# Second product of the second mixture by seven block products, with the sums of the second weights made in place

## What was changed

All steps but the two of the first unit get new code. Their second product is made of seven block products as well: the hidden columns are split in two halves, the 768 rows in two groups of three tiles, and the output columns in two halves of 256. Each of the seven products (`SECOND`) has three tiles of 128 rows, two 128-row blocks of weights and three partial products, 18 matmuls of 256 columns. VectorE builds the sums of the hidden blocks (five instructions over 768 elements a partition) and reads 21 results of 256 columns into `X`. The low parts of five of the seven hidden operands are made by GpSimd, those of P7 and P2 by VectorE; all high parts by ScalarE. Four slots hold the hidden operands in turn. The sums of both weights are made in place in the raw buffer by VectorE and GpSimd, and the second weights are loaded in two halves of the output columns, each as soon as the half's space is free. The rows are scattered to the output from within GpSimd's loop.

```diff
         raw1, raw2 = raw0[:, 0:4, :], raw0[:, 4:8, :]
+        w2h = over_at("w2h", [P, 7, 2, 256], F32R, SHARED_AT + 4 * 15360)
+        w2l = over_at("w2l", [P, 3, 2, 256], F32R, SHARED_AT + 4 * 18944)
+        t2r = over_at("t2r", [P, 4, 512], F32R, RAW_AT + 4 * 2048)
+        t3r = over_at("t3r", [P, 2, 256], F32R, SMALL_AT)
+        t3f = at(small, 0, (2, 256), "")
+        SLOT_AT = [AREA_AT, AREA_AT + 4 * 1536, AREA_AT + 4 * 3072, SHARED_AT + 4 * TMP_AT]
+        slot_hi = [over_at(f"slot_hi{j}", [P, 2, HT], F32R, SLOT_AT[j]) for j in range(4)]
+        slot_lo = [over_at(f"slot_lo{j}", [P, 2, HT], F32R, SLOT_AT[j] + 4 * 768) for j in range(4)]
+        slot_f = [None] + [at(area, 1536 * j + 768, (2, HT), "") for j in (1, 2)] + [at(shared, TMP_AT + 768, (2, HT), "")]
+        c11 = at(shared, TMP_AT + 1536, (2, HT), "")
+        c21 = at(shared, TMP_AT + 2304, (2, HT), "")
+        c22 = slot_f[1]
         ps = ctx.enter_context(nc.psum_tensor("ps", [P, 8, 512], F32))
...
@@ -516,6 +536,54 @@
+        NEXT = ("P1", "P2", "P6", "P7", "P5", "P4", "P3")
+        SECOND = ("P1", "P7", "P6", "P2", "P5", "P4", "P3")
+        SLOT = {"P1": 0, "P7": 2, "P6": 3, "P2": 0, "P5": 2, "P4": 1, "P3": 3}
+        BLOCK = {"P1": 0, "P2": 1, "P3": 2, "P5": 3, "P7": 4, "P6": 5, "P4": 6}
+        HIGH = {"P1": 1, "P4": 2, "P7": 3, "P6": 4, "P2": 5, "P5": 6, "P3": 7}
+        LOW = {"P1": 1, "P6": 2, "P5": 3, "P4": 4, "P3": 5}
+        FIRST_HIGH = {"P1": 1, "P2": 1, "P6": 2, "P4": 2, "P7": 3, "P3": 4, "P5": 5}
+        FIRST_LOW = {"P1": 1, "P2": 1, "P6": 2, "P4": 2, "P7": 3, "P5": 4, "P3": 5}
+        SECOND_PART = {"P7": 1, "P1": 2, "P2": 2, "P6": 3, "P5": 4, "P4": 5, "P3": 6}
+        SUM_BANK = (2, 6, 7)
+        SIDE_BANK = (3, 4, 5)
...
@@ -740,11 +808,23 @@
                 sp.nop()
+            sp.wait_ge(w1_lo, 4)
+            load_raw1(1)
             for u in range(1, NU):
-                sp.wait_ge(w1_lo, 4 * u)
-                load_raw1(u)
-                sp.wait_ge(w2_lo, 2 * u)
-                load_raw2(u)
+                before = (u - 1) // 2, (u - 1) % 2, 1
+                if u == 1:
+                    sp.wait_ge(w2_lo, 2)
+                else:
+                    sp.wait_ge(w2_lo, second_part(*before[0:2], 6))
+                    sp.wait_ge(m2y, multiplied(*before, 15))
+                sp.dma_start(raw2[:, :, 256:512], m2w2_rows[u // 2][u % 2][:, :, 256:512]).then_inc(raw2_ld, 16)
+                if u > 1:
+                    sp.wait_ge(m2y, multiplied(*before, 18))
+                sp.dma_start(raw2[:, :, 0:256], m2w2_rows[u // 2][u % 2][:, :, 0:256]).then_inc(left_ld, 16)
+                if u + 1 < NU:
+                    sp.wait_ge(w1_lo, 8 if u == 1 else first_part(u // 2, u % 2, 5))
+                    load_raw1(u + 1)
             sp.wait_ge(out_st, 16 * NT)
@@ -896,11 +976,42 @@
-            for b in range(2):
-                for j in range(6):
-                    t = token_tile(b, j)
-                    pool.wait_ge(acc_done, (NU - 1) * NT + 6 * b + j + 1)
+            def low_part(n, name, from_):
+                j = SLOT[name]
+                pool.wait_ge(hd_hi, hi_count(0, 1, n, name))
+                pool.tensor_tensor(slot_lo[j][:, :, :], from_, slot_hi[j][:, :, :].bitcast(F32), ALU.subtract).then_inc(pool_lo, 1)
...
+            for n in range(2 * NU - 2):
+                if n == 2 * NU - 3:
+                    for j in range(6):
+                        scatter_tile(0, j, 21 * n)
+                u, b = n // 2 + 1, n % 2
+                if b == 0:
+                    if u == 1:
+                        pool.wait_ge(prod, 29)
+                    pool.wait_ge(raw2_ld, 16 * u + 16)
+                    pool.tensor_tensor(t3f, raw2[:, 0:2, 256:512], raw2[:, 2:4, 256:512], ALU.subtract).then_inc(t_made, 1)
+                    pool.wait_ge(left_ld, 16 * u)
+                    pool.tensor_tensor(raw2[:, 0:2, 256:512], raw2[:, 0:2, 256:512], raw2[:, 0:2, 0:256], ALU.subtract).then_inc(t_made, 1)
+                    pool.wait_ge(w_sum, 4 * u - 3)
+                    pool.tensor_tensor(raw2[:, 2:4, 0:256], raw2[:, 2:4, 0:256], raw2[:, 0:2, 0:256], ALU.subtract).then_inc(t_made, 1)
+                low_part(n, "P1", c11)
+                pool.wait_ge(s_new, sums(0, 1, n, 4))
+                low_part(n, "P6", slot_f[3])
+                low_part(n, "P5", c21)
+                low_part(n, "P4", c22)
+                low_part(n, "P3", c11)
+                if b and u + 1 < NU:
+                    pool.wait_ge(w_sum, 4 * u)
+                    pool.tensor_tensor(w1f[:, 1, 3, :, :], raw1[:, 2:4, 256:512], raw1[:, 0:2, 0:256], ALU.subtract).then_inc(t_made, 1)
+            for j in (3, 4, 5, 0, 1, 2):
+                k = j % 3
+                scatter_tile(1, LOCAL.index(j), 21 * (2 * NU - 3) + (16 if j >= 3 else 19) + k)
...
@@ -1153,25 +1259,112 @@
+            def later_step(m, half, b, last):
+                more = b and not last
+                for f in range(2):
+                    wait(act, pool_lo, by_new(m, half, b, 5, 0))
+                    act.wait_ge(prod, by_step(m, half, b, 14, 1 + f))
+                    act.activation(c11[:, f, :], ps[:, f, 0:HT], ACT.Copy).then_inc(copied, 1)
+                    if b == 0 and f == 0:
+                        second_high(m, half, "T3")
+                if b == 0:
+                    second_high(m, half, "left")
+                elif more:
+                    act.wait_ge(prod, by_step(m, half, b, 14, 4))
+                    first_high(m, half, "left")
+                act.wait_ge(added, by_step(m, half, b, 6, 2))
+                act.activation(c11, c11, ACT.Relu).then_inc(relus, 1)
+                for f in range(2):
+                    act.wait_ge(prod, by_step(m, half, b, 14, 5 + f))
+                    act.activation(c21[:, f, :], ps[:, f, 0:HT], ACT.Copy).then_inc(copied, 1)
+                    if f == 0:
+                        if b == 0:
+                            second_high(m, half, "T2")
+                        act.wait_ge(relus, by_new(m, half, b, 2, 1))
+                        act.activation(slot_hi[0][:, :, :], c11, ACT.Copy).then_inc(hd_hi, 1)
+                for f in range(2):
+                    act.wait_ge(prod, by_step(m, half, b, 14, 7 + f))
+                    act.activation(c22[:, f, :], ps[:, 4 + f, 0:HT], ACT.Copy).then_inc(copied, 1)
+                if b == 0:
+                    second_high(m, half, "T1")
+                    second_high(m, half, "T4")
+                    second_high(m, half, "B22")
+                act.wait_ge(s_new, sums(m, half, b, 1))
+                act.activation(c22, c22, ACT.Relu).then_inc(relus, 1)
+                act.wait_ge(relus, by_new(m, half, b, 2, 2))
+                act.activation(slot_hi[1][:, :, :], c22, ACT.Copy).then_inc(hd_hi, 1)
+                act.wait_ge(s_new, sums(m, half, b, 2))
+                act.activation(slot_hi[2][:, :, :], slot_f[2], ACT.Copy).then_inc(hd_hi, 1)
+                act.wait_ge(s_new, sums(m, half, b, 3))
+                act.activation(slot_hi[3][:, :, :], slot_f[3], ACT.Copy).then_inc(hd_hi, 1)
+                act.wait_ge(s_new, sums(m, half, b, 4))
+                act.wait_ge(m2y, multiplied(m, half, b, 3))
+                act.activation(slot_hi[0][:, :, :], ps[:, 0:2, 0:HT], ACT.Relu).then_inc(hd_hi, 1)
+                if more:
+                    first_high(m, half, "T24")
+                act.wait_ge(s_new, sums(m, half, b, 5))
+                act.wait_ge(m2y, multiplied(m, half, b, 6))
+                act.activation(slot_hi[2][:, :, :], c21, ACT.Copy).then_inc(hd_hi, 1)
+                if more:
+                    first_high(m, half, "T3")
+                act.wait_ge(m2y, multiplied(m, half, b, 9))
+                act.activation(slot_hi[3][:, :, :], c11, ACT.Copy).then_inc(hd_hi, 1)
+                if more:
+                    first_high(m, half, "B22")
+                    first_high(m, half, "T1")
...
+            def later_unit(m, half, last=False):
+                for b in range(2):
+                    later_step(m, half, b, last)
@@ -1759,45 +1955,180 @@
...
+            def second_t2(m, half):
+                dve.wait_ge(t_made, pool_sums(m, half, 2))
+                dve.wait_ge(w2_lo, second_part(m, half, 2))
+                dve.tensor_tensor(raw2[:, 0:2, 0:256], raw2[:, 2:4, 256:512], raw2[:, 0:2, 256:512], ALU.subtract).then_inc(w_sum, 1)
...
+            def later_step(m, half, b, last):
+                more = b and not last
+                def read(i, k):
+                    dve.wait_ge(m2y, multiplied(m, half, b, 3 * i + k + 1))
+                    ta = LOCAL.index(k)
+                    tb = LOCAL.index(3 + k)
+                    name = SECOND[i]
+                    if name in ("P1", "P2"):
+                        bank, c0, tile, d0 = (SUM_BANK[k], 0, ta, 0) if name == "P1" else (SIDE_BANK[k], 256, ta, 0)
+                    elif name in ("P7", "P4"):
```

(274 more changed lines are left out.)

135 lines of the change are left out of this document (89 added, 46 removed).

## The program it belongs to

```python
def _moe2_ref(x, domain_probs, w1, w2):          # x (1536, 512), w1 (4, 512, 1024), w2 (4, 1024, 512)
    p = domain_probs / (domain_probs.sum(-1, keepdims=True) + 1e-09)
    out = np.zeros((N, D), dtype=np.float32)
    for e in range(E):
        h = np.maximum(x @ w1[e], 0.0)
        out += p[:, e:e + 1] * (h @ w2[e])
    return out.astype(np.float32)
```

## Baseline

| what | before |
|---|---|
| three timed runs, us | 747.89, 747.94, 748.75 (median 747.94) |
| profiled execution, span from first to last instruction, us | 746.8 |
| mean granted TensorE clock in it | 0.998 of full speed |
| TensorE busy, us | 735.7 (99%), 4182 matmuls |
| VectorE busy, us | 462.6 (62%), 923 instructions |
| ScalarE busy, us | 325.8 (44%), 586 instructions |
| GpSimd busy, us | 88.0 (12%), 123 instructions |
| share of the chain that ended last | TensorE 95%, of which `outputs` (L2210) 34% and `products` (L2176) 31% of the span |

### Its profile

How to read it: one execution, slowest core, us unless ns; L and a number is a source line. 1 busy time by engine, 2 the same in 40 slices (tenths; PEclk the granted TensorE clock), 3 DMA queues, 4 the chain that set the end, 5 groups by cost and what they waited for, 6 DMA issues and landing times.

```text
span 746.8 us, 11269 instructions
## 1 busy us (share of the span) xinstructions
PE 735.7 (99%) x4182; PEld 648.2 (87%) x4182; DVE 462.6 (62%) x923; ACT 325.8 (44%) x586; POOL 88.0 (12%) x123
## 2 busy tenths in 40 slices
PE   8999999999999999999999999999999999999996
PEld 4999997688888889989899898998989989889895
DVE  6776776999999876544743752654574275365342
ACT  4666655589888534214221340431432234143130
POOL 4101000217246500000000000000000000000203
PEclk9999999999999999999999999999999999999999
DMA  9879951599996110300110020030011012000102
GB/s 157 171 182 274 255 167 44 210 386 380 372 303 121 49 44 1 113 0 1 57 57 0 10 105 1 1 112 0 0 60 53 0 32 81 0 1 0 56 28 84
DMA packets 85970, 74.12 MB, mean 99 GB/s; under 512 B 52642, under 2 KB 58788, under 8 KB 85924
## 3 DMA queue, kind: packets, MB, share of 16 engines
q1 hardware_dynamic: 81924, 64.97, 28.6%
q0 software_dynamic: 3456, 8.43, 4.2%
q10 hardware_dynamic: 544, 0.13, 0.1%
HBM read 67.19 MB, written 6.33 MB: 98 GB/s over the span
## 4 chain that ended last, share of the span: by engine, by line
PE 95%; DVE 2%; issue 1%; ACT 1%; DMA 0%; POOLq 0%; POOL 0%; DVEq 0%; SPq 0%
PE ps L2210 34%; PE ps L2176 31%; PE ps L2070 12%; PE ps L1869 3%; PE ps L1878 3%; PE ps L1894 3%; PE ps L1893 2%; PE ps L1843 2%; PE ps L1912 1%; PE ps L2043 1%; PE ps L1902 1%; DMA nn_i<-in_n_local 0%; PE ps L2037 0%; PE ps L2197 0%; PE ps L2119 0%
## 5 line engine op out<-in xcount | busy, mean ns | idle before, releaser
L2176 PE MATMUL ps<-xs,w1s 128*128 128x384 f32 x1344 | 237.1, 335 | 0.4 <-DVE xs_f L1711 0.4
L2176 PEld LDWEIGHTS ps<-xs,w1s 128*128 128x128 f32 x1344 | 233.7, 188 | 2.7 <-DVE xs_f L1711 0.7
L2210 PE MATMUL ps<-w2s,h_hi 128*128 128x512 f32 x760 | 234.5, 390 | 0.0
L2210 PEld LDWEIGHTS ps<-w2s,h_hi 128*128 128x128 f32 x760 | 142.2, 188 | 28.9
L2210 PE MATMUL ps<-w2s,h_lo 128*128 128x512 f32 x380 | 148.2, 390 | 0.0
L1760 DVE SCALAR_TENSOR_TENSOR X<-ps,prn,X 128x512 f32<-128x512 f32 x84 | 63.0, 750 | 121.8 <-PE ps L2210 121.3
L1122 ACT ACTIVATE shared<-ps 128x384 f32<-128x384 f32 x94 | 45.2, 488 | 183.3 <-PE ps L2176 183.3
L1728 DVE TENSOR_TENSOR shared<-ps,shared 128x384 f32<-128x384 f32 x96 | 52.2, 556 | 91.4 <-ACT shared L1122 68.1
L2210 PEld LDWEIGHTS ps<-w2s,h_lo 128*128 128x128 f32 x380 | 71.3, 188 | 14.9
L903 POOL DMA_INDIRECT out<-X,dst_i x12 | 11.6, 968 | 477.7 <-DVE X L1760 477.7
L1125 ACT ACTIVATE h_hi<-shared 128x384 fp32r<-128x384 f32 x96 | 49.7, 525 | 36.2 <-DVE shared L1728 36.2
(11 more groups left out here) (200 smaller groups left out, 846.9 us busy)
## 6 DMA issues: line engine op xcount, KB each, us to landing
ring<-in_moe_w SPq DMA_DIRECT2D x24, 1024.0 KB, 15.6
raw<-in_moe_w SPq DMA_DIRECT2D x16, 1024.0 KB, 5.0
shared<-in_moe_w SPq DMA_DIRECT2D x8, 1024.0 KB, 15.1
X<-in_v SPq DMA_DIRECT2D x16, 192.0 KB, 2.8
ys_d<-X SPq DMA_DIRECT2D x8, 384.0 KB, 3.3
X<-in_k SPq DMA_DIRECT2D x14, 192.0 KB, 4.1
shared<-in_q SPq DMA_DIRECT2D x14, 192.0 KB, 4.3
X<-in_v SPq DMA_DIRECT2D x16, 96.0 KB, 2.7
```

The lines of the kernel that those rows point to most:

```text
L2176: mm = pe.matmul(out_, w1s[:, wp, WI[name], c, f * P:(f + 1) * P], xs[:, 3 * b:3 * b + 3, xp, XI[name], c, :], start=(not onto and x == 0 ...
L2210: mm = pe.matmul(ps[:, 6 + k % 2, :], h_, w2s[:, wp, c, :], start=(x == 0 and c == 0), stop=(x == 2 and c == 3))
```

## Measured

Slower: a run takes 0.93% more time than it did.

The kernel became slower. It takes 755.5 us (median of four runs, 754.4 to 756.6) against 748.3 us of the kernel before, run beside it on the same chip (747.9 to 749.0): ratio 1.0093, 95% interval 1.0078 to 1.0108, so it is 0.9% slower, a small loss but clear of the noise.

A forecast was written before the change was run, and what follows sets the result against it. The prediction took the last stage to be bound by TensorE, its matmuls following one another with nothing between. It summed 747.9 - 17 us of TensorE's time + 7 us of new waits = 738 us, range 731 to 750.

The forecast's parts named there:

- What TensorE saves: 14 rewritten steps: second product of 256-column matmuls at an estimated 120 ns, 15.1 us, 1.2 us less; 17 us without waits.
- The new waits: Rewritten steps: VectorE's extra reads and GpSimd's low parts delay TensorE, P5's about 0.6 us; 0.5 us a step, 7 us.
- The rival that I named: Rewritten steps: VectorE's strict order makes TensorE wait 1.6 us a step at seven hand-overs; 753 us; slower given 0.16.
- The end of the program: The last reads and scatters, after the steps: claimed to hardly change, with no time set aside.

## Review

### Why the forecast of a faster kernel was wrong

I forecast 738 us, as 747.9 less 17 us of TensorE's time plus 7 us of new waits; the kernel took 755.5 us. The main cause is a cost that stood in no term of the sum and in no rival: **the longer body of TensorE's loop no longer stays on hand, so that its instructions are fetched anew after each way back, and TensorE stands still meanwhile.** In the profiled run the two ways back cost 6.05 and 7.55 us. With the loop body halved and nothing else changed, the kernel took 744.1 us, 11.45 us less, and 0.67% less than the kernel before.

- **What TensorE saves: right.** I had drawn a line through the matmuls of 384 and 512 columns and put one of 256 at 120 ns. The 126 of a step took 15.07 us, 119.6 ns each. Without waits a step is 29.63 us against 30.98 us on average before, 18.7 us over 14 steps where I had said 17.
- **The loop's code: missing.** The body grew from 624 to 840 matmuls, each with a weight load of its own. In the kernel before the trace shows no instruction transfer between 500 and 620 us, in the changed one eight of 16 KB, and with half the body none again from TensorE's queue. After each of the two ways back TensorE stood for 2.1 + 0.7 us and 3.0 + 1.9 us, both times with the second stop after the same seven matmuls, and with nothing to wait for but that: by the trace's packet records one packet of 16 KB comes in ahead of the end of each stop, at 489.6, 492.9, 617.8 and 621.7 us, and TensorE starts again 1.4 to 2.1 us after it. These packets took 1.1 to 2.0 us, with weight transfers beside them, and those from 499 to 597 us 0.96 to 1.3 us; what the weight transfers add to the stops, no run isolates.
- **The clock after the pause.** A pause costs more than its length. In the first product after the way back the 84 matmuls took 17.9 us of work instead of 14.56 us. The rows of the stretches show why (us, busy time of PE, PEld, DVE, ACT, POOL, granted clock, share of the DMA engines, GB/s):

```profile
489.10:491.20 2.10, 0.04 (x1) 0.00 (x0) 2.10 (x4) 0.00 (x0) 1.26 (x1) 1.00 0.44 142
491.20:493.60 2.40, 2.33 (x7) 1.83 (x7) 1.25 (x3) 0.29 (x1) 1.47 (x1) 0.58 0.05 15
493.60:494.20 0.60, 0.00 (x0) 0.00 (x0) 0.00 (x0) 0.60 (x2) 0.00 (x0) 0.50 0.11 27
494.20:496.00 1.80, 1.75 (x5) 1.76 (x6) 0.69 (x1) 0.11 (x1) 0.00 (x0) 0.50 1.02 390
496.00:498.00 2.00, 2.00 (x8) 2.00 (x8) 0.00 (x0) 1.43 (x2) 0.00 (x0) 0.50 0.41 158
498.00:500.00 2.00, 2.00 (x12) 2.00 (x11) 1.15 (x3) 0.00 (x1) 0.00 (x0) 0.89 0.03 8
500.00:502.00 2.00, 2.00 (x14) 2.00 (x13) 1.79 (x2) 1.29 (x3) 0.03 (x1) 1.00 0.00 0
```

TensorE idles to 491.2 us; the granted clock is 0.58 in the next 2.4 us and 0.50, the level of 1.2 GHz, from 493.6 to 498 us, before it is back at full speed, 2.4 GHz, from 500 us. Of the 6.05 us that this way back cost, 2.8 us are standstill and 3.3 us are matmuls at the slower clock.

- **The new waits: the mechanism half right, the place and the size wrong.** I had looked for the wait in the steps that split weights, and it is there. But I had put it at the low part of P5's hidden block, made by GpSimd, at 0.6 us in each of them, and had allowed 0.5 us in every one of the 14 steps, 7 us in all. It is at P3, the last product: its weight block's low part stands in VectorE's order behind the three reads of P4, and P4 has just been multiplied when P3 should start. That costs 1.56 us in seven steps, 10.9 us. On top of the halved loop, moving this one instruction ahead of the reads gave 6.2 us (737.9 us, of which 5.2 us in the 14 steps); leaving out two more of VectorE's low parts, with a copy on ScalarE in their place and so an output that lacks them, gave another 5.3 us (732.6 us) and all but one of the steps their 29.6 us. So about half was the order, and half that VectorE was behind, two of its subtractions taking 1.55 and 1.78 us beside GpSimd's where 0.69 us is usual.
- **The rival that I named was half right, and its number near by luck.** It had VectorE, with 25 us of work in a step of 30, make TensorE wait 1.6 us in every step, and 753 us. VectorE did so in half of the steps, by 1.56 us (27.2 us of work in one of 31.2); in the other half (24.2 us of work) TensorE did not wait at all. That 753 us lies near the 755.5 us measured is chance: without the loop's code, which the rival did not have, the kernel took 744.1 us.
- **The end of the program: 2.5 us that I had put at nothing.** Before, the last reads of VectorE came 2.72 us apart, and each scatter was issued in between. Now six row tiles are finished within 3.6 us, and GpSimd issues their scatters one after the other, 1.27 us each. From the start of VectorE's last read to the end of the span it was 5.9 us and is 8.4 us. This is read from the two traces; no run isolates it.

The Trainium skill, "Runtime: NRT & Kernel Launch", section "Instruction fetch mechanics", gives TensorE an instruction store of 128 KiB, filled in blocks of 16 KiB or 256 instructions, and says that a taken branch whose target is outside of the current window of two blocks forces a fetch before the engine goes on. The trace agrees with the blocks (packets of 16 KB) and with the standstill after the branch. By the 64 bytes an instruction that follow from the Trainium skill's figures, the new body of 1,680 matmuls and weight loads and 178 other instructions is an estimated 119 KB. By the store of 128 KiB it should just have fitted; by the window of two blocks none of the three loops would. Measured, it was fetched anew each round, while about 84 KB before and 59 KB with half the loop, by the same estimate, were not; so neither figure gives the limit, and the measurement decides. Where between 84 and 119 KB it lies, no run here shows.

### What to carry to other kernels

When a change adds instructions to the body of a loop, count them, and look in the trace whether instruction transfers stop after the first round; if they go on, and "issue" stands at the way back, a shorter body with more rounds is worth a try (here it gave 11.45 us, beside the 18.7 us of TensorE's time that the whole change saved). An operand that the next product waits for does not belong in an engine's queue behind the reads of the product just before it. And before work is moved to GpSimd, see what VectorE does beside it.

### What the runs showed of the hardware that I had not expected

VectorE and GpSimd hold each other up in instructions that read two operands from SBUF. Two VectorE instructions and one of GpSimd in the changed kernel (start us, us, engine line):

```profile
344.45 0.69 DVE L2013 TENSOR_TENSOR raw<-raw 128x512 f32<-128x512 f32 x1
345.18 2.23 DVE L2016 TENSOR_TENSOR raw<-raw 128x512 f32<-128x512 f32 x1
```

```profile
345.01 1.85 POOL L982 TENSOR_TENSOR slot_lo<-shared,slot_hi 128x768 fp32r<-128x768 f32 x1 [10.74 <-ACT slot_hi L1321]
```

An addition of 512 elements (L2013) takes 0.69 us nearly alone, and the subtraction of the same size behind it (L2016) 2.23 us, since it starts 0.17 us after GpSimd's; it ends 0.55 us after that one's end, at 346.86 us. The low part of the last weight block shows it on one and the same instruction: 0.68 us on average after GpSimd is done, 1.78 us where its new order put it beside GpSimd. GpSimd loses too: 2.29 us instead of 1.85 us for a subtraction of 768 elements that began while VectorE's held-up one was under way. The reads, which have one operand in PSUM, show no such delay: all 294 of them lie between 464 and 487 ns. The Trainium skill, "SBUF — State Buffer", section "SBUF: two separate sides", says that VectorE with two SBUF inputs and a GpSimd instruction that reads SBUF share a pair of ports that one of them holds for a whole instruction while the other waits; the trace agrees.
